# Large matmuls on ones in TensorE's pauses, a new order up to tile one, and two thirds of the normalised rows transposed by VectorE and DMAs from tile three on

## The chip, the cores and the metric

The kernel runs on one core of a Trainium2 chip. The metric is the device time of one execution in microseconds (us), as the median of several runs; lower is better. All data are float32, and each product of two float32 matrices is made of three matmuls on parts ("hi" and "lo") that TensorE takes at full rate.

## The reference

Three layers follow one another on 4 x 768 = 3072 rows of 512 values (8 heads of 64):

```python
# 1: attention in chunks of 32 rows, each over 16 rows to the left, itself, 8 to the right, and 8 memory rows
scores = scale * np.matmul(q_c, k_full.transpose(0, 1, 3, 2))
scores = scores - np.max(scores, axis=-1, keepdims=True)
a = np.exp(scores)
a = a / (np.sum(a, axis=-1, keepdims=True) + 1e-09)
out[:, :, c_start:c_end] = np.matmul(a, v_full)
# 2: a gated layer; xp is x with 4 rows of zeros ahead, the convolution has 5 taps
gate_pre += conv_w[k][None, None, :] * xp[:, k:k + S, :]
gate = 1.0 / (1.0 + np.exp(-gate_pre))
x = (gate * (x @ w_val)) @ w_out
# 3: layer norm, up to 2048, relu, down to 512, residual
xn = (x - mu) / np.sqrt(var + 1e-06) * g_ln
return x + np.maximum(xn @ w_ch1, 0.0) @ w_ch2
```

## The kernel before

**Tiles.** The rows are cut into 8 tiles of 384 (t = 0 to 7), each tile into 3 parts of 128 rows. A part is also a unit U of attention (24 in all). For tile n the stages are: scores (`qk`), softmax, probabilities times values (`pv`), convolution and gate, `val`, `project` (which gives y), moments and `normalize` (which gives `xn`, 128 rows x 512), the transpose of `xn` (`transpose_xn`: four 128x128 matmuls against the identity for each part, out of one row of the program, L583), its split into `xt_hi` (ScalarE, `round_xt`, L752) and `xt_lo` (VectorE, `xt_lo_part`, L957), and the wide layer.

**The wide layer** has 16 steps s per tile: `up(t, s)` (12 matmuls of 384 columns into z), relu and split by ScalarE (L759) and VectorE (L962), and `down(t, s)` (9 matmuls of 512 columns into acc), which PE runs one step behind `up`. Between them PE runs the work of the next tile n = t + 1: `val` in steps 6 to 9, `project` in steps 11 to 13, and in step 15, behind `up(t, 15)` and ahead of `down(t, 14)`, the 12 transposes of `xn`. Then come `down(t, 14)`, `down(t, 15)` and `up(t + 1, 0)`, which needs all three parts of `xt_hi` and `xt_lo`.

**The order** is written out by hand, engine by engine: each engine's block is a list of calls, and semaphores tie them together. An engine that waits keeps back everything behind it. SyncE (SP) issues every DMA on one queue, in the order of its list; there is a wait ahead of many of them.

**The start** (up to tile one) runs attention and gate of tile 0 with other banks and helpers: `transpose_first`, `pv_first`, `val_first`, `project_part`. Weights come in pieces of 128x512 (`load_piece`, pieces 0 to 3 of w_val, 4 to 7 of w_out, from 8 on of w_1), and ScalarE (`split_hi`), VectorE or GpSimd (`split_lo`) split each into hi and lo. w_2 is split in the same manner during tile 0 (`split_w2_hi`, `split_w2_lo`), kept in DRAM, and loaded again for each later tile (`load_w2`, 512 KB each, ring of 4). `keep_busy` is a run of 128x512 matmuls on ones, whose result nobody reads.

```python
            keep_busy(7)
            qk(0)
            keep_busy(4)
            qk(1)
```

## Time and profile before

| | us |
|---|---|
| median of 3 runs | 756.18 (755.95 to 759.35) |
| the profiled execution's own time | 757.58 |
| span of its trace | 755.8 |
| own time outside the span | 1.78 |

| engine | busy us | share |
|---|---|---|
| PE (TensorE matmuls) | 739.2 | 98% |
| DVE (VectorE) | 381.1 | 50% |
| ACT (ScalarE) | 220.8 | 29% |
| POOL (GpSimd) | 155.3 | 21% |

The span runs from the first to the last instruction; PE is busy for 739.2 us of it, so all its idle time is 16.6 us. A matmul's row in the timeline shows its own duration, but matmuls overlap: the time that one costs is the distance between the starts of two in a row. In a timeline each row stands for one or more instructions alike: its start, the time that it covers, engine, line, operation, output and inputs, count, and in brackets the idle time ahead of it with what ended it.

### The profile page before, as it was taken

The numbers are of one execution on the slowest core, as the hardware profiler recorded it, in microseconds if no ns is written. First come the engines' busy times: TensorE is split into PE (matmuls) and PEld (weight loads), VectorE is DVE, ScalarE is ACT, GpSimd is POOL, SyncE is SP. The second block draws the span as 40 slices with busy tenths as digits, with TensorE's granted clock in tenths as the row PEclk, the third lists the DMA queues.
The fourth block names the chain that finished last, engine by engine and source line by source line (L and its number), as shares of the span: only waits on it lengthen the run. The fifth ranks groups of instructions, "written<-read, shape, count | busy, mean of one in ns | idle before, by whom it ended". The sixth has DMA issues, their size and how long they took to land.

```text
span 755.8 us, 14115 instructions
## 1 busy us (share of the span) xinstructions
PE 739.2 (98%) x5915; PEld 664.1 (88%) x5915; DVE 381.1 (50%) x780; ACT 220.8 (29%) x396; POOL 155.3 (21%) x148
## 2 busy tenths in 40 slices
PE   6889999999999999999999999999999999999998
PEld 4868898899888998889988999889998989989997
DVE  5766864755356544666347652565634735123111
ACT  3766453223312323123222231213222222112110
POOL 4758445211121012110111101201011101100000
PEclk8799999999999999999999999999999999999999
DMA  7946944572244621555234632436223432224341
GB/s 234 300 135 209 329 152 169 168 250 91 85 161 140 202 86 69 184 162 170 85 119 141 202 139 84 155 119 215 87 82 105 154 112 84 86 103 160 112 139 70
DMA packets 37870, 110.56 MB, mean 146 GB/s; under 512 B 4528, under 2 KB 4656, under 8 KB 37808
## 3 DMA queue, kind: packets, MB, share of 16 engines
q1 hardware_dynamic: 37808, 109.67, 43.5%
q8 instruction: 47, 0.77, 0.4%
q14 instruction: 15, 0.12, 0.1%
HBM read 94.97 MB, written 14.68 MB: 145 GB/s over the span
## 4 chain that ended last, share of the span: by engine, by line
PE 94%; DMA 3%; DVE 1%; ACT 1%; issue 1%; POOL 1%; SPq 0%; DVEq 0%; POOLq 0%
PE acc L436 12%; PE acc L438 12%; PE acc L437 12%; PE z L436 12%; PE z L438 12%; PE z L437 12%; PE m L436 5%; PE m L438 5%; PE m L437 5%; PE m L506 2%; PE scores L454 2%; DMA v<-in_v_first 1%; PE scores L583 1%; PE scores L506 1%; DMA k<-in_k_t 1%
## 5 line engine op out<-in xcount | busy, mean ns | idle before, releaser
L962 DVE SCALAR_TENSOR_TENSOR hid_lo<-z,hid_hi 128x384 fp32r<-128x384 f32 x128 | 71.3, 557 | 275.5 <-ACT hid_hi L759 274.6
L436 PE MATMUL z<-xt_hi,w_hi 128*128 128x384 f32 x512 | 173.5, 339 | 0.9 <-DVE xt_lo L957 0.6
L438 PE MATMUL z<-xt_hi,w_lo 128*128 128x384 f32 x512 | 172.3, 336 | 0.0
L437 PE MATMUL z<-xt_lo,w_hi 128*128 128x384 f32 x512 | 172.1, 336 | 0.0
L759 ACT ACTIVATE hid_hi<-z 128x384 fp32r<-128x384 f32 x128 | 62.8, 490 | 349.5 <-PE z L438 349.5
L436 PE MATMUL acc<-w,hid_hi 128*128 128x512 f32 x384 | 152.8, 398 | 2.3 <-issue 2.3
L438 PE MATMUL acc<-w,hid_lo 128*128 128x512 f32 x384 | 151.6, 395 | 0.0
L437 PE MATMUL acc<-w,hid_hi 128*128 128x512 f32 x384 | 151.3, 394 | 0.0
L436 PEld LDWEIGHTS z<-xt_hi,w_hi 128*128 128x128 f32 x512 | 96.2, 188 | 7.5 <-DVE xt_lo L957 0.8
L437 PEld LDWEIGHTS z<-xt_lo,w_hi 128*128 128x128 f32 x512 | 96.2, 188 | 5.3
L438 PEld LDWEIGHTS z<-xt_hi,w_lo 128*128 128x128 f32 x512 | 96.2, 188 | 0.0
L438 PEld LDWEIGHTS acc<-w,hid_lo 128*128 128x128 f32 x384 | 72.0, 187 | 17.2
L436 PEld LDWEIGHTS acc<-w,hid_hi 128*128 128x128 f32 x384 | 72.0, 188 | 15.8 <-issue 2.6
L437 PEld LDWEIGHTS acc<-w,hid_hi 128*128 128x128 f32 x384 | 72.1, 188 | 12.9
L1071 POOL TENSOR_TENSOR h_lo<-gate_xn,h_hi 128x384 fp32r<-128x384 f32 x32 | 32.4, 1014 | 231.5 <-ACT h_hi L735 231.5
L928 DVE SCALAR_TENSOR_TENSOR gate_xn<-x_raw,conv,gate_xn 128x384 f32<-128x384 f32 x112 | 70.8, 632 | 3.0
L888 DVE STREAM_TRANSPOSE probs_t<-probs 32x256 f32<-32x256 f32 x160 | 69.5, 434 | 3.9 <-POOL probs L1058 1.9
L1066 POOL TENSOR_TENSOR x_lo<-x_raw,x_hi 128x512 fp32r<-128x512 f32 x24 | 30.9, 1292 | 119.1 <-ACT x_hi L710 119.1
L436 PE MATMUL m<-x_hi,wv_hi 128*128 128x384 f32 x116 | 39.2, 338 | 0.0
L438 PE MATMUL m<-x_hi,wv_lo 128*128 128x384 f32 x116 | 39.2, 338 | 0.0
L437 PE MATMUL m<-x_lo,wv_hi 128*128 128x384 f32 x116 | 38.9, 336 | 0.0
L1058 POOL TENSOR_TENSOR probs<-probs,row_inv 128x512 f32<-128x512 f32 x23 | 24.3, 1057 | 70.1 <-DVE row_inv L874 70.1
(140 smaller groups left out, 804.8 us busy)
## 6 DMA issues: line engine op xcount, KB each, us to landing
w<-w_kept SPq DMA_DIRECT2D x112, 512.0 KB, 3.3
k<-in_k_t SPq DMA_DIRECT2D x23, 384.0 KB, 6.4
w_kept<-w SPq DMA_DIRECT2D x16, 512.0 KB, 5.1
v<-in_v_w SPq DMA_DIRECT2D x20, 384.0 KB, 5.0
out_y<-y SPq DMA_DIRECT2D x24, 256.0 KB, 4.4
q<-in_q_t SPq DMA_DIRECT2D x23, 256.0 KB, 5.3
stage<-in_w SPq DMA_DIRECT2D x18, 256.0 KB, 5.0
y<-in_w SPq DMA_DIRECT2D x14, 256.0 KB, 4.5
```

The source lines that it names most:

```text
L436: pe.matmul(dst, sh, mh, start=first, stop=False)
L437: pe.matmul(dst, sh, ml, start=False, stop=False)
L438: return pe.matmul(dst, sl, mh, start=False, stop=last)
L454: last = pe.matmul(scores_of(U)[c * CHUNK:(c + 1) * CHUNK, half, base + hh * WIN:base + (hh + 1) * WIN], q_of(U)[rows, hh, c * CHUNK:(c + ...
L506: last = pe.matmul(pv_bank(U, h // 2)[part:part + D, col:col + 2 * CHUNK], v_of(U)[:, cp, h, :], probs_t[U % 2][:, cp, h, :], start=True, ...
L759: act.activation(hid_hi[j % 2][:], z[:, j % 2, 0:TILE], ACT.Relu).then_inc(hidhi_done, 1)
L888: last = dve.transpose(probs_t[U % 2][row:row + CHUNK, pair, :, col:col + CHUNK], probs_of(U)[c * CHUNK:(c + 1) * CHUNK, :, b * CHUNK:(b + ...
L928: dve.scalar_tensor_tensor(conv_acc(n, j), x_raw[:, j, k:k + TILE], conv[:, j, k:k + 1], conv_acc(n, j), ALU.mult, ALU.add).then_inc(tap_d ...
L962: dve.scalar_tensor_tensor(hid_lo[j % 2][:], z[:, j % 2, 0:TILE], 0.0, hid_hi[j % 2][:].bitcast(F32), ALU.max, ALU.subtract).then_inc(hidl ...
L1058: pool.tensor_tensor(probs_of(U), probs_of(U), inv, ALU.mult).then_inc(norm_done, 1)
L1066: pool.tensor_tensor(x_lo[:, :, cols], x_raw[:, :, HALO + g * P:HALO + (g + 1) * P], x_hi[:, :, cols].bitcast(F32), ALU.subtract).then_inc ...
L1071: pool.tensor_tensor(h_lo[:, j, :], gate(j), h_hi[:, j, :].bitcast(F32), ALU.subtract).then_inc(hlo_done, 1)
```

## The change

**The start.** `keep_busy` is called seven times more in PE's list (29 matmuls of 512 columns more). SP issues `load_v(0)` ahead of the first pieces and without the wait for `qk_in[1]`, `load_v(2)` as soon as v(0) has landed, and then weight pieces with at most two in flight; slots of the pieces change (`stage_of`). `scale_third` moves the scaling of the third unit's probabilities from GpSimd to VectorE. ScalarE rounds x of tile 0 ahead of pieces 4 and 5. `qk(3)` moves from ahead of `val_first` into the projections, `transpose_first(3)` behind them, and `pv_first(3)` behind `qk(4)`; `maxes(3)` goes behind the gates, and `exps(3)` behind the sigmoids. Part 0 of tile 0 is normalised by ScalarE (`normalize_first`, with `shift` from GpSimd), and the moments are read from acc. w_2's first piece is split ahead of unit 3's x and unit 4's scaling. `up_first` runs the first up step of a tile in another order: four products of the hi parts, four with the weight's lo part, and then, behind the wait for all of `xt_lo`, four with `xt_lo`.

```diff
+            def scale_third():
+                dve.wait_ge(inv_done, SUB)
+                dve.wait_ge(norm_done, SUB - 1)
+                inv = row_inv[:, 0, :].rearrange("p (h one) -> p h one", one=1).broadcast_to([P, H, WIN])
+                dve.tensor_tensor(probs_of(2), probs_of(2), inv, ALU.mult).then_inc(norm_done, 1)
...
+            def normalize_first():
+                act.wait_ge(shift_done, 1)
+                act.wait_ge(hlo_done, KB)
+                act.activation(xn(0), acc[0], ACT.Identity, bias=shift[:], scale=rstd[:, 0:1]).then_inc(xn_done, 1)
...
+            def up_first(t):
+                pe.wait_ge(xthi_done, SUB * (t + 1))
...
+                for k in range(KB):
+                    pe.matmul(dst, w1[0][:, k, cols], xt_hi[:, k, :], start=k == 0, stop=False)
...
+                pe.wait_ge(xtlo_done, SUB * (t + 1))
+                for k in range(KB):
+                    last = pe.matmul(dst, w1[0][:, k, cols], xt_lo[:, k, :], start=False, stop=k == KB - 1)
```

**From tile three on** (n = 2 to 7, six tiles): parts 0 and 1 of `xn` are no longer transposed by PE. Behind `normalize(n, s)` VectorE transposes each 32x32 block in place of its 128x512 part (`dve.transpose`) into `stage`; SP puts the result to DRAM with four DMAs (one for each 32 partitions, in runs of 32 floats, 128 bytes, so that the blocks come to lie in the transposed order), and gets it back with one DMA of 128x512. Part 2 is transposed by PE as before. `round_xt` and `xt_lo_part` take the parts in the order 0, 2, 1, and the first waits until `up(t, 15)` is done.

```diff
+TURNED = 2
...
+            def put_blocks(n, s):
+                sp.wait_ge(turn_done[s], n - 1)
+                wait(sp, xt_in[s], 16 * (n - 3))
+                kept = xt_kept[n % 2, s].rearrange("(b f) k (a r) -> a f k b r", b=4, a=4)
+                for a in range(4):
+                    rows = slice(a * CHUNK, (a + 1) * CHUNK)
+                    sp.dma_start(kept[a], turned(s)[rows, :].rearrange("f (k b r) -> f k b r", b=4, r=CHUNK)).then_inc(
+                        xt_out[s], 16)
+            def get_blocks(n, s):
+                sp.wait_ge(xt_out[s], 16 * 4 * (n - 1))
+                wait(sp, xtlo_done, SUB * n if n > 2 else 0)
+                sp.dma_start(stage[:, TURNED + s, :], xt_kept[n % 2, s].rearrange("p k n -> p (k n)")).then_inc(
+                    xt_in[s], 16)
...
+                    if 1 < t + 1 < NT and s == 13:
+                        put_blocks(t + 1, 1)
+                        get_blocks(t + 1, 0)
                     load_w2(NB * t + s + RING - 1)
...
+                    if 1 < t + 1 < NT and s == 12:
+                        put_blocks(t + 1, 0)
+                    if 1 < t + 1 < NT and s == 13:
+                        get_blocks(t + 1, 1)
...
+                if n > 1 and s < TURNED:
+                    dve.wait_ge(xn_done, SUB * n + s + 1)
...
+                    dve.transpose(turned(s), xn(s)).then_inc(turn_done[s], 1)
```

**PE's order in the start.** Before, from `qk(0)` to `val_first` (`m<-h_hi` is keep_busy, `64x32` is pv_first, `128x128` is transpose_first; two units' q, k, v and probabilities lie in gate_xn and y):

```order
L454 MATMUL scores<-k,q 32x64 x32
L624 MATMUL m<-h_hi 128x512 x4
L454 MATMUL z<-k,q 32x64 x32
L454 MATMUL scores<-gate_xn 32x64 x32
L468 MATMUL acc<-ident,probs 128x128 x4
L485 MATMUL z<-first_t,v 64x32 x32
L468 MATMUL acc<-ident,probs 128x128 x4
L468 MATMUL acc<-ident,y 128x128 x4
L485 MATMUL scores<-first_t,v 64x32 x32
L485 MATMUL z<-first_t,y 64x32 x32
L454 MATMUL acc<-k,q 32x64 x32
L517 MATMUL m<-x_hi,wv_hi 128x384 x4
```

The same place now:

```order
L697 MATMUL m<-h_hi 128x512 x4
L525 MATMUL acc<-ident,probs 128x128 x4
L697 MATMUL m<-h_hi 128x512 x4
L542 MATMUL z<-first_t,v 64x32 x32
L697 MATMUL m<-h_hi 128x512 x3
L525 MATMUL acc<-ident,probs 128x128 x4
L697 MATMUL m<-h_hi 128x512 x2
L525 MATMUL acc<-ident,y 128x128 x4
L542 MATMUL scores<-first_t,v 64x32 x32
L542 MATMUL z<-first_t,y 64x32 x32
L697 MATMUL m<-h_hi 128x512 x3
L574 MATMUL m<-x_hi,wv_hi 128x384 x4
```

`qk(3)` (acc<-k,q) has left this place, and each wait has matmuls on ones ahead of it.

**PE behind the last projection.** Before, up to the first `up`:

```order
L485 MATMUL m<-first_t,v 64x32 x32
L583 MATMUL z<-ident,gate_xn 128x128 x8
L583 MATMUL acc<-ident,gate_xn 128x128 x4
L454 MATMUL scores<-k,q 32x64 x32
L436 MATMUL z<-xt_hi,w_hi 128x384
```

Now:

```order
L697 MATMUL m<-h_hi 128x512 x6
L637 MATMUL z<-ident,gate_xn 128x128 x4
L525 MATMUL scores<-ident,probs 128x128 x4
L637 MATMUL z<-ident,gate_xn 128x128 x4
L637 MATMUL acc<-ident,gate_xn 128x128 x4
L511 MATMUL scores<-k,q 32x64 x32
L542 MATMUL m<-first_t,v 64x32 x32
L662 MATMUL z<-xt_hi,w_hi 128x384 x4
```

`pv_first(3)` went from the head of this stretch to its end, and `transpose_first(3)` came in.

**VectorE and SP at the end of a later tile.** VectorE before, from the normalisation of part 1 (step 13) to the first `xt_lo` (step 15):

```order
L951 TENSOR_SCALAR gate_xn<-y,mean_var,rstd 128x512
L888 STREAM_TRANSPOSE probs_t<-probs 32x8x32 x4
L962 SCALAR_TENSOR_TENSOR hid_lo<-z,hid_hi 128x384
L951 TENSOR_SCALAR gate_xn<-y,mean_var,rstd 128x512
L888 STREAM_TRANSPOSE probs_t<-probs 32x8x32 x8
L962 SCALAR_TENSOR_TENSOR hid_lo<-z,hid_hi 128x384
L957 TENSOR_TENSOR xt_lo<-m,xt_hi 128x4x128
```

VectorE now:

```order
L1066 TENSOR_SCALAR gate_xn<-y,mean_var,rstd 128x512
L1074 STREAM_TRANSPOSE stage<-gate_xn 128x512
L997 STREAM_TRANSPOSE probs_t<-probs 32x8x32 x4
L1084 SCALAR_TENSOR_TENSOR hid_lo<-z,hid_hi 128x384
L1066 TENSOR_SCALAR gate_xn<-y,mean_var,rstd 128x512
L997 STREAM_TRANSPOSE probs_t<-probs 32x8x32 x8
L1084 SCALAR_TENSOR_TENSOR hid_lo<-z,hid_hi 128x384
L1079 TENSOR_TENSOR xt_lo<-stage,xt_hi 128x4x128
```

The transpose of part 1 stands between its normalisation and the transposes of unit 3(n + 1) + 1's probabilities. SP now, where before the two loads `w_3<-w_kept` and `w_0<-w_kept` stood in a row:

```order
L390 DMA w_3<-w_kept 128x1024 [waits w2_out_3,ch2_done]
L399 DMA xt_kept<-stage 128x4x32 [waits turn_done_0]
L399 DMA xt_kept<-stage 128x4x32 x3
L399 DMA xt_kept<-stage 128x4x32 [waits turn_done_1]
L399 DMA xt_kept<-stage 128x4x32 x3
L405 DMA stage<-xt_kept 128x512 [waits xt_out_0]
L390 DMA w_0<-w_kept 128x1024 [waits w2_out_0,ch2_done]
L405 DMA stage<-xt_kept 128x512 [waits xt_out_1]
```

Ten DMAs and four kinds of waits came in; the loads of w_2 behind them wait for them.

## Rows read from the trace of the kernel before

**Rows 1.** The page: busy time, clock by slice, chain that ended last

```profile
PE 739.2 (98%) x5915; PEld 664.1 (88%) x5915; DVE 381.1 (50%) x780; ACT 220.8 (29%) x396; POOL 155.3 (21%) x148
...
PEclk8799999999999999999999999999999999999999
...
PE 94%; DMA 3%; DVE 1%; ACT 1%; issue 1%; POOL 1%; SPq 0%; DVEq 0%; POOLq 0%
```

**Rows 2.** Waits of PE: who was waited for, us in total, times, longest

```profile
PE z L485 <- DMA v<-in_v_first: 2.8, 1, 2.8
PE acc L436 <- issue: 2.3, 1, 2.3
PE m L517 <- ACT x_hi L710: 1.9, 1, 1.9
```

**Rows 3.** Stretches: us, busy time and count by engine, granted clock, DMA

```profile
10.00:15.00 5.00, 2.15 (x88) 1.75 (x75) 4.19 (x9) 2.25 (x4) 2.07 (x3) 0.65 0.78 256
...
20.00:25.00 5.00, 3.36 (x143) 2.96 (x138) 3.29 (x5) 1.82 (x4) 1.34 (x2) 0.50 0.96 340
```

**Rows 4.** Timeline of PE in the start

```profile
13.99 1.93 PE L485 MATMUL z<-first_t,v 64*64 64x32 f32 x64 [2.82 <-DMA v<-in_v_first]
...
20.25 1.93 PE L485 MATMUL z<-first_t,y 64*64 64x32 f32 x64
22.49 1.18 PE L454 MATMUL acc<-k,q 64*32 64x64 f32 x64 [0.31 <-DMA k<-in_k_t]
25.53 1.65 PE L517 MATMUL m<-x_hi,wv_hi 128*128 128x384 f32 x4 [1.86 <-ACT x_hi L710]
...
44.37 2.06 PE L485 MATMUL m<-first_t,v 64*64 64x32 f32 x64
...
50.63 0.45 PE L436 MATMUL z<-xt_hi,w_hi 128*128 128x384 f32 x1 [0.62 <-DVE xt_lo L957]
...
57.39 0.47 PE L436 MATMUL acc<-w,hid_hi 128*128 128x512 f32 x1 [2.31 <-issue]
```

**Rows 5.** Timeline of ScalarE in the start

```profile
23.15 1.29 ACT L680 ACTIVATE wo_hi<-stage 128x512 fp32r<-128x512 f32 x2 [3.30 <-DMA stage<-in_w_out]
24.35 1.13 ACT L710 ACTIVATE x_hi<-x_raw 128x512 fp32r<-128x512 f32 x2
```

**Rows 6.** Timeline of VectorE in the start

```profile
22.24 0.69 DVE L904 COPY x_raw<-z 128x512 f32<-128x512 f32 x1 [0.90 <-PE z L485]
```

**Rows 7.** Timeline of GpSimd at the first split of w_2

```profile
55.02 1.04 POOL L1058 TENSOR_TENSOR probs<-probs,row_inv 128x512 f32<-128x512 f32 x1 [1.82 <-DVE row_inv L874]
56.02 1.27 POOL L1050 TENSOR_TENSOR w<-stage,w 128x512 fp32r<-128x512 f32 x1
```

**Rows 8.** Timeline of PE at the end of tile one (n = 2)

```profile
230.84 0.60 PE L583 MATMUL m<-ident,gate_xn 128*128 128x128 f32 x4
231.27 1.04 PE L583 MATMUL scores<-ident,gate_xn 128*128 128x128 f32 x8
232.06 0.48 PE L436 MATMUL acc<-w,hid_hi 128*128 128x512 f32 x1
...
236.34 0.34 PE L436 MATMUL z<-xt_hi,w_hi 128*128 128x384 f32 x1
```

**Rows 9.** Timeline of VectorE at the same place

```profile
224.32 0.54 DVE L951 TENSOR_SCALAR gate_xn<-y,mean_var,rstd 128x512 f32<-128x512 f32 x1
224.89 1.79 DVE L888 STREAM_TRANSPOSE probs_t<-probs 32x256 f32<-32x256 f32 x4
```

**Rows 10.** DMA issues: output and input, queue, count, KB each, us to landing

```profile
w<-w_kept SPq DMA_DIRECT2D x112, 512.0 KB, 3.3
...
out_y<-y SPq DMA_DIRECT2D x24, 256.0 KB, 4.4
...
ident<-in_ident_in SPq DMA_DIRECT2D x1, 64.0 KB, 4.3
```

**Rows 11.** Timeline of SP's queue behind tile one

```profile
236.90 1.43 SPq L368 DMA_DIRECT2D out_y<-y  x3
```

More of the change, by code:

```diff
@@ L96, in norm_at, with parts_of, build @@
     return {s + 1: sub for s, sub in project_at(t).items()}
-W1_AT = {0: 2, 1: 2, 2: 1, 3: 2, 4: 1, 9: 1, 10: 2, 11: 1}
+TURNED = 2
+def parts_of(n):
+    return (0, 1, 2) if n < 2 else (0, 2, 1)
+W1_AT = {0: 1, 1: 2, 2: 1, 3: 2, 4: 2, 8: 1, 9: 2, 10: 1}
 assert EARLY + sum(W1_AT.values()) == PIECES
-def build(nc, q_t, k_t, v_first, v_w, w_val, w_out, w_1, w_2, conv_t, g_t, ident_in, w2_kept, out):
+def build(nc, q_t, k_t, v_first, v_w, w_val, w_out, w_1, w_2, conv_t, g_t, ident_in, w2_kept, xt_kept, out):
     ctx = ExitStack()
@@ L400, in _ @@
             load_w2_raw(3)
-            for n in range(EARLY, EARLY + SUB):
+            for n in range(EARLY + 1, EARLY + SUB):
                 load_piece(n)
-            load_w2_raw(0)
-            load_w2_raw(1)
             load_qk(5)
@@ L597, in up @@
                 last.then_inc(ch1_done, 1)
+            def up_first(t):
+                pe.wait_ge(xthi_done, SUB * (t + 1))
+                cols, dst = slice(0, P), z[:, 0, 0:TILE]
+                if t == 0:
+                    pe.wait_ge(xtlo_done, 1)
+                    pe.wait_ge(w_hi_done, EARLY)
+                for k in range(KB):
+                    pe.matmul(dst, w1[0][:, k, cols], xt_hi[:, k, :], start=k == 0, stop=False)
+                if t == 0:
+                    lo_wait(pe, EARLY - 1)
+                for k in range(KB):
+                    pe.matmul(dst, w1[1][:, k, cols], xt_hi[:, k, :], start=False, stop=False)
+                pe.wait_ge(xtlo_done, SUB * (t + 1))
+                for k in range(KB):
+                    last = pe.matmul(dst, w1[0][:, k, cols], xt_lo[:, k, :], start=False, stop=k == KB - 1)
+                last.then_inc(ch1_done, 1)
             def down(t, j):
@@ L618, in down, with keep_busy @@
                     last.then_inc(ch2_done, 1)
-            def keep_busy(count):
+            def keep_busy(count, width=512):
                 ones = h_hi[:, :, :].rearrange("p k n -> p (k n)")
                 for _ in range(count):
-                    pe.matmul(m1[:, :], ones[:, 0:P], ones[:, P:P + 512], start=True, stop=True)
+                    pe.matmul(m1[:, 0:width], ones[:, 0:P], ones[:, P:P + width], start=True, stop=True)
             pe.wait_ge(ones_done, 1)
@@ L654, in _ @@
                 for s in range(NB):
-                    up(t, s)
+                    if s == 0:
+                        up_first(t)
+                    else:
+                        up(t, s)
                     for U in pv_at(t).get(s, []):
@@ L665, in _ @@
                         if s == NB - 1:
-                            for sub in range(SUB):
+                            for sub in range(TURNED if n > 1 else 0, SUB):
                                 transpose_xn(n, sub)
@@ L716, in first_tap @@
                     act.wait_ge(halo_done, n + 1)
-                    wait(act, xt_done, SUB * n)
+                    wait(act, xt_done, xt_transposed(n))
+                    for s in range(TURNED):
+                        wait(act, turn_done[s], n - 2)
                     if n == 0:
@@ L828, in _ @@
                     if s == NB - 1:
-                        for sub in range(SUB):
+                        for sub in parts_of(n):
                             round_xt(n, sub)
@@ L989, in _ @@
             apply_gate(0, 3)
+            maxes(3)
+            moments(0, 0)
+            negate_mean()
             inverses(3)
-            halo(1)
-            moments(0, 0)
             moments(0, 1)
-            normalize(0, 0)
             moments(0, 2)
@@ L999, in _ @@
                 xt_lo_part(0, s)
+            maxes(4)
             x_to_sbuf(3)
-            maxes(4)
-            inverses(4)
+            halo(1)
+            inverses(FIRST)
             for t in range(NT):
```

177 lines of the change are left out of this document (114 added, 63 removed).

## The prediction

> **What bounds the kernel now.** I read the page first. PE is busy for 739.2 of 755.8 us and the chain that ended last is PE for 94% [rows 1], so from the second tile on only work taken off PE, or an idle time newly put in, can move the end. PE's idle time is 16.6 us in all. The waits of PE say where: v by DMA 2.8, an unnamed one ahead of the first down step 2.3, ScalarE's x_hi 1.9 us, all once each [rows 2], all in the start. Then the stretches: from 10 to 15 us the granted clock is 0.65 with PE busy for only 2.15 of 5 us, and from 20 to 25 it is 0.50, the lower of its two levels (1.2 of 2.4 GHz) [rows 3]; behind the second of 40 slices the clock is 9 tenths or more throughout [rows 1]. So there are two questions: what the start gives, and whether the tile ends, which have no idle time now, keep it so when a DMA stands in them.
>
> **Tile ends: what comes off PE.** At the end of tile one, eight transposes start at 231.27 and the next matmul at 232.06: 0.79 us for eight. All twelve, with the four from 230.84, take 1.22 us [rows 8]. The rows' own durations (0.27 us each) overlap and are not their price. From n = 2 on eight of the twelve go, in six tiles: 6 x 0.79 = **4.7 us**. Tile n = 1 keeps its twelve. Bounds: 4.0, if filling the array behind the switch of shapes takes some of it, and 5.5. Nothing hides this gain, since PE runs without a gap there.
>
> **Tile ends: what is put in.** The price is zero as long as part 1 comes back in time; part 0 is a step earlier. The time table, with the clock of tile one [rows 8, 9]:
> - Deadline. up(t+1, 0) starts at 236.34, and with 0.79 less in front at 235.55. All xt_hi must be there by then; xt_hi and xt_lo take 0.6 and 0.7 us (ScalarE's two x_hi of the same size take 1.13 [rows 5]). For hi, part 1 must have landed at 234.9. For lo, up_first puts eight matmuls in front (the 24 of two up steps in the start lie between 50.63 and 57.39 - 2.31 = 55.08, 0.185 each [rows 4]), so 1.5 us later, less the 0.7: that is not tighter than hi.
> - Turned. Part 1 is normalised at 224.32 + 0.54 = 224.86. A transpose of 256 columns on 32 partitions takes 1.79 / 4 = 0.45 us in the row behind; for 512 columns on 128 partitions I take twice that, 0.9 us, if the four bands of partitions run side by side. If they don't, it is 3.6. So 225.8.
> - Put. Four issues on SP at 0.48 each (three stores in 1.43 [rows 11]) end at 227.7, the last one begins at 227.2. The only 64 KB transfer in the trace took 4.3 us to land, with the queue full [rows 10]: 231.5. Below that, take 512 KB in 3.3 us and 256 KB in 4.4 as signs that most of a landing doesn't go by size: 2.5 us, so 229.7. No row shows a transfer in runs of 128 bytes, and this is the term that I know least.
> - Get. 256 KB, between 2.6 (below the 3.3 of 512 KB) and 3.3: landed between 232.4 and 234.9. I take 233.6, **1.3 us ahead of the deadline**. The upper end meets it exactly.
>
> What is queued behind these waits: on SP the loads of w_2 for steps 0 and 1 of the next tile, some 3 us later than now; they take 3.3 us [rows 10] and the first is wanted by down(t+1, 0) more than 4 us behind 236.34, so nobody waits. On VectorE 0.9 us each in steps 12 and 13 ahead of the probabilities' transposes and the relu's lo part; VectorE is busy half of the time [rows 1], and down(14) wants that relu only behind up(15). ScalarE now takes the parts in the order 0, 2, 1, so part 2 isn't kept back by part 1. Price of all of it: 0.
>
> The Trainium skill, page "VectorE: DVE Perf Modes", section "The three transpose paths", warns that a plain DMA copy whose access pattern does the transposing is 19 times slower than the crossbar transpose. Here the 32x32 blocks are turned before the DMA and the DMA only places whole runs of 32 floats, so I don't apply the factor; it stands among the rivals, and no run so far shows such a transfer. By the factor the return would be late by many us in every tile, and without it the return is where the rows put it.
>
> **The start, up to val_first** (25.53 us [rows 4]). (a) v(0) is waited for until 13.99. It is now issued about 1.4 us earlier, without the wait for q and k of unit 1 and ahead of the pieces. Between 12.0 and 13.99; I take 12.9. The pause is filled with matmuls on ones, which end by then. (b) From there to the end of pv_first(2), at 20.25 + 1.93 = 22.18, PE transposes at the low clock; at the high one, with v(2) issued at v(0)'s landing, the end comes at about 20.6. The pv's themselves gain nothing: 64 matmuls take 1.93 us at the low clock and 2.06 at 44.37 at the high one. (c) From 22.18 to 25.53 ScalarE rounded two pieces of w_out for which it had waited 3.30 us, and only then x [rows 5]. They now come behind x: a copy of x by VectorE (0.69 [rows 6]) and one x_hi (0.6) remain, some 1.5 us with handovers, and qk(3), 1.18 us, is gone from there. So val_first at 22.1: **-3.4 us**, between -1.4 (only c) and -4.5. If the clock is up, the first 12 matmuls save another 1.5 us, but VectorE's convolutions then set the pace anyway, so I count that as nothing.
>
> **From val_first to the first up** (50.63). The chain convolution, gate, h_lo runs on VectorE and GpSimd and moves with (a) to (c). But qk(3) (about 0.9 us at the high clock) now lies inside the projections; maxes(3) (two passes over 512 columns, at the 0.69 of [rows 6] 1.4 us) lies ahead of the moments on VectorE; and pv_first(3), 2.06 us, which filled PE at 44.37 while the moments ran, now stands behind the last transpose and qk(4), on the path. Against it, part 0 is normalised by ScalarE and the moments don't wait for y's copy. Laid out from these durations, up starts at 48.3: 1.1 of the 3.4 us is **given back**. Bounds 0 and 2.5.
>
> **The first down step.** It waited 2.31 us until 57.39 [rows 4]: GpSimd scaled unit 4's probabilities from 55.02 and split w_2's first piece from 56.02 to 57.29 [rows 7], which is the release that the wait doesn't name. The split now goes first, by 4 us or so, and ScalarE loads the exponentials' table in the gates' stretch already. What is late next is VectorE's relu_lo(0) behind inverses(4), and it is ready about 1 us before the second up ends. **-2.3 us**, between 0 and -2.3.
>
> **Sum.** -3.4 + 1.1 - 2.3 - 4.7 = -9.3 us. Against the profiled execution's own 757.58 that is 748.3; it lies 1.4 above the median of the runs, 756.18, so the median comes to 746.9. With every term at its good end it is 756.18 - 4.5 - 2.3 - 5.5 = 743.9, at its bad end without a late return 756.18 - 1.4 + 2.5 - 4.0 = 753.3.
>
> **Rivals.**
> 1. The blocks come back late (the slower side). For: the upper end of my own time table stands at the deadline, the 128-byte runs have no row, and the wait would come six times. Against: 1.3 us of room. Each us beyond the deadline costs 6; the change becomes slower than before when part 1 lands 9.3 / 6 = 1.55 us behind 234.9. If a put takes 4 us longer than I take, the lateness is 2.7, and the time 746.9 + 16.2 = 763. If only 2 us longer, 0.7 late, 751.
> 2. The copy in small runs is slow outright. If the four puts don't overlap and each takes the 4.3 us of the 64 KB row, the last lands at 225.8 + 17.2 = 243.0, the get at 246.3, 11.4 late: 746.9 + 68 = 815. The skill's rule above would be this case or worse. For: no such row. Against: three stores issued in 1.43 us land in 4.4 each [rows 10, 11], so they do overlap.
> 3. The start doesn't move: v's landing, the pieces with only two in flight or VectorE's chain take back what the new order frees, and only the 4.7 and part of the 2.3 stay. Time 756.2 - 4.7 - 1 = 750.5. For: the DMA engines' share is 0.78 from 10 to 15 us and 0.96 from 20 to 25 [rows 3], so earlier issues may only queue. Against: ScalarE's wait for the pieces is plainly out of the way of x.
> 4. TensorE's matmuls on ones stand in the way: 29 of them, 0.2 to 0.45 us each by the clock, ahead of work that is ready. At worst 3 us of the start, 750: the same range as 3.
>
> **Chances.** Forecast 0.62; rival 1 0.20, of it 0.12 slight (up to 1.5 us of lateness, 747 to 756) and 0.08 more; rival 2 0.03; rivals 3 and 4 together 0.15. What a measurement of this kernel can tell from no change is about 0.5%, 3.8 us: faster is below 752.4, slower above 760.0. Faster: 0.62 x 0.98 + 0.15 x 0.8 + 0.12 x 0.4, 0.77. Slower: 0.03 + 0.06, 0.09. Same: 0.14. The range, 743.5 to 756.5, takes in the good ends, the start that doesn't move and the slight lateness; outside lie the worse latenesses and little else.
>
> **What would show it.** In the profile after: 48 transposes of xn by PE instead of 8 x 12 = 96, 4 in a row at the tile ends from n = 2 on; no idle time of PE on xt_hi or xt_lo there (rival 1 shows it six times, on a DMA into stage); the landing of xt_kept<-stage below 4.3 us and of stage<-xt_kept below 3.3; one VectorE transpose of 128x512 at 0.9 us. In the start: granted clock 1.00 from 10 to 25 us, val_first at 22, the first up at 48.3, no wait of 2.3 ahead of the first down. The prediction is wrong if part 1 lands behind the deadline, or if the first up starts later than 50.

## The result, and the profile after

| | before | after |
|---|---|---|
| median of 7 runs each | 757.89 us (755.95 to 759.49) | 752.25 us (750.55 to 754.42) |
| ratio after to before | | 0.9926 [0.9913, 0.9940] |
| profiled execution, own time | 757.58 | 751.23 |
| span of its trace | 755.8 | 749.4 |

The change makes the kernel 5.6 us faster, 0.7%. The forecast was 9.3 us faster and 746.9 us; the direction and the range hold, and the size is 3.7 us too large. The other 1.7 us between 746.9 and 752.25 are the median of the kernel before: with more runs it is 757.89 and not 756.18.

The page of the kernel after, its engines and granted clock, answers to [rows 1]. Where the clock was low in the first two of the 40 slices before (8 and 7 tenths), it is now 9 tenths or more throughout:

```profile
PE 739.6 (99%) x5892; PEld 662.1 (88%) x5892; DVE 389.7 (52%) x793; ACT 222.8 (30%) x397; POOL 155.3 (21%) x148
...
PEclk9999999999999999999999999999999999999999
...
DMA packets 64945, 116.88 MB, mean 156 GB/s; under 512 B 30065, under 2 KB 30193, under 8 KB 64881
```

The waits of PE, in total, times, longest one, answer to [rows 2]. The longest ones of before are gone or smaller: the DMA of v (2.8), the unnamed one ahead of the first down step (2.3), x_hi (1.9, now 0.6):

```profile
PE m L697 <- DVE h_hi L936: 1.7, 1, 1.7
PE scores L542 <- issue: 0.9, 1, 0.9
PE acc L491 <- POOL h_lo L1196: 0.8, 2, 0.6
PE m L574 <- ACT x_hi L795: 0.6, 1, 0.6
```

The stretches of the start (length, then busy time of PE, PEld, DVE, ACT and POOL with counts, granted clock, DMA share, GB/s) answer to [rows 3]: 1.00 where 0.65 and 0.50 stood.

```profile
10.00:15.00 5.00, 5.00 (x143) 4.08 (x128) 4.68 (x11) 2.79 (x5) 2.47 (x3) 1.00 0.99 361
15.00:20.00 5.00, 3.94 (x137) 3.13 (x136) 3.60 (x4) 2.77 (x6) 3.67 (x3) 1.00 0.64 201
20.00:25.00 5.00, 4.43 (x41) 3.91 (x34) 4.58 (x7) 4.55 (x7) 4.31 (x4) 1.00 0.38 129
```

PE in the start (start, us, line, operation) answers to [rows 4]: pv_first(0) at 13.11, val_first at 21.72 instead of 25.53, the first up at 48.59 instead of 50.63, and the first down at 52.93 with no wait, instead of 57.39.

```profile
13.11 1.27 PE L542 MATMUL z<-first_t,v 64*64 64x32 f32 x64
...
21.72 0.97 PE L574 MATMUL m<-x_hi,wv_hi 128*128 128x384 f32 x4 [0.57 <-ACT x_hi L795]
...
48.59 0.97 PE L662 MATMUL z<-xt_hi,w_hi 128*128 128x384 f32 x4
...
52.93 0.39 PE L491 MATMUL acc<-w,hid_hi 128*128 128x512 f32 x1
```

PE at the end of tile one answers to [rows 8]. Four transposes and not twelve: from the first of them to the next matmul 0.35 us, where it was 1.22, so 0.87 less.

```profile
226.82 0.60 PE L637 MATMUL scores<-ident,gate_xn 128*128 128x128 f32 x4
227.17 0.48 PE L491 MATMUL acc<-w,hid_hi 128*128 128x512 f32 x1
...
231.45 0.87 PE L662 MATMUL z<-xt_hi,w_hi 128*128 128x384 f32 x4
```

The way of part 1 there, first SyncE (the issues of two puts and of the gets), then ScalarE, then VectorE, answers to [rows 5, 9, 11]:

```profile
214.77 9.41 SPq L399 DMA_DIRECT2D xt_kept<-stage  x8
224.23 0.62 SPq L405 DMA_DIRECT2D stage<-xt_kept  x1
224.94 0.39 SPq L390 DMA_DIRECT2D w<-w_kept  x1
225.73 0.32 SPq L405 DMA_DIRECT2D stage<-xt_kept  x1
```

```profile
227.41 0.63 ACT L850 ACTIVATE xt_hi<-stage 128x512 fp32r<-128x512 f32 x1
227.93 0.59 ACT L850 ACTIVATE xt_hi<-scores 128x512 fp32r<-128x512 f32 x1
229.99 0.63 ACT L850 ACTIVATE xt_hi<-stage 128x512 fp32r<-128x512 f32 x1 [1.47 <-DMA stage<-xt_kept]
```

```profile
220.28 0.54 DVE L1066 TENSOR_SCALAR gate_xn<-y,mean_var,rstd 128x512 f32<-128x512 f32 x1
220.85 0.71 DVE L1074 STREAM_TRANSPOSE stage<-gate_xn 128x512 f32<-128x512 f32 x1
```

Part 1 is there at 229.99 and must be there at 231.45 - 0.63 = 230.8: 0.8 us of room. The DMA issues (KB each, median us to landing; the second line mixes part 0's gets, 3.0 to 3.5 us, with part 1's, 4.0 to 4.4):

```profile
xt_kept<-stage SPq DMA_DIRECT2D x48, 64.0 KB, 2.5
stage<-xt_kept SPq DMA_DIRECT2D x12, 256.0 KB, 3.7
```

**Where the gain is, by checkpoints.** The first matmul of `down(t, 14)`, right behind the transposes, marks each tile end:

| behind tile | before | after | difference |
|---|---|---|---|
| 0 | 141.52 | 137.07 | -4.45 |
| 1 | 232.06 | 227.17 | -4.89 |
| 2 | 322.61 | 317.22 | -5.39 |
| 3 | 413.15 | 407.27 | -5.88 |
| 4 | 503.73 | 497.33 | -6.40 |
| 5 | 594.27 | 587.41 | -6.86 |
| 6 | 681.30 | 673.95 | -7.35 |

The start gives 4.45 us, as forecast (4.6). But a tile gives only 0.48 us, though 0.87 us of transposes left it and PE waits nowhere in it. The rest, 0.4 us a tile, must lie in matmuls that are as many as before and yet take longer. In the trace of before an up step (first matmul of `up` to the first matmul of what follows) takes 2.09 us. In that of after, 58 of the 104 ordinary ones (those that no work of the attention follows) take 2.11 or more, and their mean is 2.104. Two neighbours, one of either kind:

```profile
692.94 0.34 PE L491 MATMUL z<-xt_hi,w_hi 128*128 128x384 f32 x1
...
695.02 0.39 PE L491 MATMUL acc<-w,hid_hi 128*128 128x512 f32 x1
...
697.11 0.34 PE L491 MATMUL z<-xt_hi,w_hi 128*128 128x384 f32 x1
...
699.24 0.39 PE L491 MATMUL acc<-w,hid_hi 128*128 128x512 f32 x1
```

The first takes 2.08, the second 2.13. Over the whole tile that begins at 227.17, summed from start to start, the 192 matmuls of `up` take 33.99 us and in the same tile of before 33.70: 0.29 of the missing 0.38. The other 0.08 stand in the 36 matmuls of `project` (8.27 and 8.19). It is not chance: from the second tile to the seventh the steps s = 2, 4, 6 to 9 and 15 are slow in each tile, and in the last tile every odd step. The prediction has no term for that.

Behind the last row of the table another 1.0 us is given back, so that the two spans differ by 6.35 us and not by 7.35. 0.34 of it are slow up steps of the last tile. The other 0.66 us come behind the last matmul: it starts at 745.13 of 749.4 us now and at 752.14 of 755.8 before, and the last store of y lands 3.86 us behind that start and no longer 3.20. Seven of the eight kernels here that have both halves of the change show this (4.2 to 4.3 us from the last matmul's start to the end); e6 and all kernels without one of the halves have 3.7. What causes it is open.

### The profile page after: what moved, and what is told of

Same layout as the page of the kernel before. It is cut to its first block, busy times and chain, and to the rows that moved or that the text cites. A ratio compares the mean times of both kernels' runs of the same rounds, so it can differ in the third digit from the quotient of the medians.

```text
span 749.4 us, 14179 instructions
## 1 busy us (share of the span) xinstructions
PE 739.6 (99%) x5892; PEld 662.1 (88%) x5892; DVE 389.7 (52%) x793; ACT 222.8 (30%) x397; POOL 155.3 (21%) x148
## 2 busy tenths in 40 slices
DMA packets 64945, 116.88 MB, mean 156 GB/s; under 512 B 30065, under 2 KB 30193, under 8 KB 64881
## 4 chain that ended last, share of the span: by engine, by line
PE 95%; DVE 2%; DMA 1%; issue 0%; ACT 0%; POOL 0%; SPq 0%
PE acc L491 12%; PE acc L493 12%; PE acc L492 12%; PE z L491 11%; PE z L493 11%; PE z L492 11%; PE m L493 5%; PE m L492 5%; PE m L491 5%; PE scores L511 2%; PE m L563 2%; PE z L662 1%; PE z L666 1%; PE z L669 1%; PE scores L563 1%; DMA gate_xn<-in_k_t 1%
## 5 line engine op out<-in xcount | busy, mean ns | idle before, releaser
L491 PE MATMUL z<-xt_hi,w_hi 128*128 128x384 f32 x480 | 162.7, 339 | 0.0
L493 PE MATMUL z<-xt_hi,w_lo 128*128 128x384 f32 x480 | 161.9, 337 | 0.0
L492 PE MATMUL z<-xt_lo,w_hi 128*128 128x384 f32 x480 | 161.7, 337 | 0.0
L491 PEld LDWEIGHTS z<-xt_hi,w_hi 128*128 128x128 f32 x480 | 90.1, 188 | 5.6
L492 PEld LDWEIGHTS z<-xt_lo,w_hi 128*128 128x128 f32 x480 | 90.1, 188 | 5.1
L493 PEld LDWEIGHTS z<-xt_hi,w_lo 128*128 128x128 f32 x480 | 90.1, 188 | 0.0
```

The costliest lines, as they stand in the source:

```text
L491: pe.matmul(dst, sh, mh, start=first, stop=False)
L492: pe.matmul(dst, sh, ml, start=False, stop=False)
L493: return pe.matmul(dst, sl, mh, start=False, stop=last)
```

## The experiments

**The address of xt_hi.** The change allocates two one-column tensors, `neg_mean` and `shift`, ahead of `xt_hi`. Each takes 32 bytes of a partition, so that `xt_hi`, which the up steps stream, begins at byte 208,544 and no longer at 208,480 (32 and 96 beyond a multiple of 128). `xt_lo`, the four hid tensors and all others behind it move by the same 64 bytes. Experiment e1_addresses is the kernel after with these two at the end:

```
-        neg_mean = sb("neg_mean", [P, 1])
-        shift = sb("shift", [P, 1])
...
+        neg_mean = sb("neg_mean", [P, 1])
+        shift = sb("shift", [P, 1])
```

> The changed kernel with the two new one-column tensors neg_mean and shift allocated last, so that xt_hi, xt_lo and the hid tensors lie at the addresses that they have in the kernel before. Nothing else differs. In the trace of the changed kernel, some up steps take 2.12 us where every one took 2.09 before (matmuls 0.1765 apart instead of 0.1736), about 0.4 us in each tile. If the addresses do that, the steps return to 2.09 and the time falls by 2.5 to 3 us, to a ratio of about 0.989 to the kernel before. If they don't, ratio and steps stay as in the changed kernel, 0.9926.

Measured: 749.85 us, ratio 0.9903 [0.9879, 0.9927], span 747.7. No up step of 104 takes 2.11; their mean is 2.0885. Two neighbours in its trace:

```profile
691.50 0.34 PE L491 MATMUL z<-xt_hi,w_hi 128*128 128x384 f32 x1
...
693.59 0.39 PE L491 MATMUL acc<-w,hid_hi 128*128 128x512 f32 x1
...
695.67 0.34 PE L491 MATMUL z<-xt_hi,w_hi 128*128 128x384 f32 x1
...
697.76 0.39 PE L491 MATMUL acc<-w,hid_hi 128*128 128x512 f32 x1
```

Its interval overlaps that of the kernel after. The other direction settles it: e10_before_moved is the kernel before with nothing but a tensor of 64 bytes, which nobody uses, ahead of `xt_hi`.

```
+        spare = sb("spare", [P, 16])
```

> The kernel before with a spare tensor of 64 bytes ahead of xt_hi, and nothing else: xt_hi, xt_lo and all behind them move from the addresses of before to those that they have in the changed kernel. In the run with neg_mean and shift allocated last no up step took over 2.11 us, against 58 of 104 in the changed kernel. If the address is the whole cause, more than half of the up steps here take 2.12 and the time rises by 0.4 us a tile, 2.5 to 3.5 us, a ratio of 1.003 to 1.005. If it takes the address together with the new order, all steps stay at 2.09 and the ratio is 1.000.

Measured: 760.65 us, 1.0036 [1.0023, 1.0049], 2.7 us slower, by one line that does no work. 55 of its 102 ordinary up steps take 2.11 or more (mean 2.1029), a quick and a slow one side by side:

```profile
703.92 0.34 PE L437 MATMUL z<-xt_hi,w_hi 128*128 128x384 f32 x1
...
706.01 0.39 PE L437 MATMUL acc<-w,hid_hi 128*128 128x512 f32 x1
...
708.10 0.34 PE L437 MATMUL z<-xt_hi,w_hi 128*128 128x384 f32 x1
...
710.22 0.39 PE L437 MATMUL acc<-w,hid_hi 128*128 128x512 f32 x1
```

The slow steps are those that are slow in the kernel after. So the addresses alone cost 2.7 us on the kernel before, and on the kernel after 1.7 us by the two ratios. By the traces it is 3.0: about 0.38 in each of six tiles and 0.3 in the first and the last (e1's matmuls of `up` take 33.71 us in the second tile, those of `project` 8.19). Which of the moved tensors does it is not separated. It can't be only that TensorE reads a moved operand: `project` is slower too (8.32 us in e10), and none of its operands has moved. Why only half of the steps suffer is open.

**Each half alone.** e2_start_only keeps the new start and sets the turned parts to none; e3_tiles_only is the kernel before, with its own start and addresses, plus the turned parts.

```
-TURNED = 2
+TURNED = 0
...
-    return (0, 1, 2) if n < 2 else (0, 2, 1)
+    return (0, 1, 2)
```

> The changed kernel with all transposes of xn back on PE (no turning, no blocks to DRAM and back), in all tiles; the new start and up_first stay. If the terms simply add, the start gives what the traces differ by at the end of tile 0, 4.45 us (141.52 against 137.07 for the first matmul behind the transposes), minus whatever slower up steps cost: 4.0 to 4.5 us, ratio 0.9945. If the slow up steps come with the new start or up_first, they are here as well and the gain is 1.5 to 2 us, ratio 0.9975. If they come from the turned blocks, every up step here is 2.09.

Of e3, beside the kernel before:

```
+                    if 1 < t + 1 < NT and s == 12:
+                        put_blocks(t + 1, 0)
...
-                            for sub in range(SUB):
+                            for sub in range(TURNED if n > 1 else 0, SUB):
```

> The kernel before with only the tile ends changed: parts 0 and 1 turned by VectorE and sent through DRAM from n = 2 on, PE transposes part 2. Start and up steps are those of before, without up_first. In the changed kernel PE saves 0.87 us at each of six tile ends and waits nowhere there: 5.2 us if the up steps stay at 2.09 (ratio 0.993), 2.9 us if the slow up steps come from the turned blocks (ratio 0.996). Part 1's xt_lo was ready 0.1 us ahead of the next tile's first up, so without up_first a wait of up to 0.2 us a tile may show.

Measured: e2 757.01 us, 0.9988 [0.9975, 1.0000]; e3 759.51 us, 1.0025 [1.0010, 1.0040]. Alone, the start gains 0.9 us, hardly clear of the noise, and the turned parts cost 1.9 us, though the whole gains 0.7%. e2 has the new addresses (57 slow up steps); e3 has the old ones and no slow step. Its PE waits behind the first tile are these (total, times, longest):

```profile
PE scores L496 <- issue: 2.1, 2, 1.2
PE z L478 <- DVE xt_lo L1013: 1.0, 2, 0.8
```

Three causes can be seen: parts that come back late (1.0); pauses inside a qk, in the middle of a row of equal tiny matmuls, which no semaphore ends (2.1); and a first tile that is 1.6 us longer than that of before, which in this execution is the clock. From 55 to 60 us, behind the wait of 2.3 ahead of the first down step, the granted clock is 0.66, where before has 1.00 behind the same wait, and the matmuls of that down step follow each other every 0.43 us and not every 0.23. Where it waits for nothing its tile takes 89.68 us instead of 90.54, the 0.87 of the transposes in full.

e14_start_addresses is e2 with the addresses of e1, and so the start alone:

```
 TURNED = 0
...
-        neg_mean = sb("neg_mean", [P, 1])
-        shift = sb("shift", [P, 1])
...
+        neg_mean = sb("neg_mean", [P, 1])
+        shift = sb("shift", [P, 1])
```

> The new start and up_first alone (all transposes of xn on PE), with neg_mean and shift allocated last, so that xt_hi lies where it does in the kernel before. The same without that move of addresses was at 0.9988, 0.9 us. The address alone cost the kernel before 0.0036, 2.7 us. If both just add, this is at 0.9952, 3.6 us shorter than before, and the start has its predicted size of about 4.6 us less one stall; the tile ends then account for the rest of 0.9858. If it stays at 0.998 or above, the start is worth little by itself and gains only together with the turned blocks.

Measured: 754.44 us, 0.9940 [0.9920, 0.9961]: 4.5 us faster than before, where e2 gained 0.9. The two intervals don't touch, which shows the cost of the address once more (here 3.6 us, with wide bounds). Its trace has no slow up step, but one of the pauses inside a qk, in a tile that is 1.4 us longer than its neighbours (the trace of the kernel after has no such tile), and a granted clock of 0.87 from 50 to 55 us:

```profile
379.56 0.32 PE L511 MATMUL scores<-k,q 64*32 64x64 f32 x9 [1.20 <-issue]
```

**The pauses.** Does their place depend on how many instructions stand ahead? e9_before_shifted is the kernel before with 20 tiny matmuls on ones, 64 columns wide, in a pause of its start, where PE waits for v in any case:

```
+            keep_busy(20, 64)
```

> The kernel before with 20 small matmuls on ones (64 columns) between the first transpose_first and the first pv_first, where PE waits 2.8 us for v. They cost nothing there; they only move all later PE instructions by 40 places in PE's stream. Three of the experiments so far showed stalls of 0.9 to 1.4 us that nothing released, in the middle of a qk of a later tile, two of them in the same two tiles, and the traces of before and of the changed kernel none. If such stalls depend on where an instruction lies in the stream, they show here, and the ratio is 1.001 to 1.004. If they are chance, or come from the blocks' DMAs, the time is within 0.5 us of before.

Measured: 760.62 us, 1.0034 [1.0021, 1.0048], 2.6 us slower. Its first up starts at 50.81 (before 50.63), so the 20 matmuls themselves cost next to nothing there. The span is 3.0 us longer, in two pieces. A later qk pauses, in a tile that takes 91.71 us and not 90.57:

```profile
385.51 0.31 PE L454 MATMUL scores<-k,q 64*32 64x64 f32 x5 [0.89 <-issue]
```

And its first tile is 1.6 us longer, 92.51 instead of 90.89. That is the clock again, behind the same wait of 2.3 us as in e3. The stretch in e9, two matmuls of its first down step, and the stretch in before:

```profile
55.00:60.00 5.00, 2.67 (x8) 1.97 (x7) 4.14 (x11) 4.43 (x8) 4.79 (x5) 0.76 0.03 8
...
58.08 0.63 PE L437 MATMUL acc<-w,hid_hi 128*128 128x512 f32 x1
58.51 0.63 PE L438 MATMUL acc<-w,hid_lo 128*128 128x512 f32 x1
...
55.00:60.00 5.00, 2.69 (x13) 2.24 (x13) 4.14 (x10) 4.25 (x8) 4.98 (x5) 1.00 0.07 11
```

So of the 3.0 us between the two traces only the 1.1 of the pause can speak for the place in the stream; the 1.6 are a clock that falls behind that wait in some executions and not in others. Such a lower clock costs the kernel before too: 25 of its 69 repeats have a mean granted clock of 0.986 and take 759.1 us on average, 22 have 0.989 and take 757.9, 17 have 0.991 and take 756.9. The timed 2.6 us are not this clock, for over its eleven executions e9 has a mean clock of 0.9905 and before, measured with it, 0.9889. So that the place in the stream costs something is shown by the timed runs; the one trace shows 1.1 of it as a pause, and where the rest lies is open.

What the pauses are, the traces show further. Beside the queue of the data (q1) they record one for instructions:

```profile
q8 instruction: 47, 0.77, 0.4%
```

These are 47 transfers of 16 KB, one in 16 us on average. Behind 200 us the traces of all kernels have eleven pauses that no semaphore or engine in the trace ends, of 0.16 to 1.41 us (nine inside a qk, two inside an up step, those of e1 and e12). Each of the eleven ends between 2.2 and 2.7 us after the start of one of these transfers. So it is likely that PE waits there for its instructions; no experiment isolates it. What decides in which kernels the transfer comes too late is open; e9 has one such pause where before has none, and that is one trace of each.

**The matmuls on ones.** The kernel after has 36 of them and the kernel before 11. So the change adds 25, and not 29 as the text ahead of the prediction, the prediction and two expectations have it: the four that stood ahead of qk(1) are among the 29. e4_no_ones is the kernel after with the 11 of before.

```
-            keep_busy(3)
+            keep_busy(4)
             qk(1)
-            keep_busy(4)
```

> The changed kernel without the 29 added matmuls on ones; everything else in its new order. Theory one, by the trace of before: the granted clock falls to 0.50 again between 12 and 27 us, the transposes and the first matmuls of val_first run at half speed, and the start is 1 to 2 us longer (ratio 0.994 to 0.995). Theory two: pv_first and the waits set the start, VectorE's chain takes the rest, and the time stays within 0.5 us of the changed kernel (0.9926). Theory three, the ones stand in the way: 0.5 to 1 us shorter.

Measured: 754.97 us, 0.9958 [0.9940, 0.9975], 2.4 us slower than the kernel after. But its first up comes only 0.76 later (49.35), and it has two pauses in a qk that the kernel after lacks (1.14 and 0.89). So e12_small_ones keeps all instructions of e1 at their places and makes 26 of the 36 only 16 columns wide:

```
-            keep_busy(4)
+            keep_busy(4, 16)
```

> The changed kernel with the addresses of before, in which 26 of the 29 added matmuls on ones are 16 columns wide instead of 512. All later PE instructions keep their place in the stream, which the run without the ones did not (it was 2.4 us slower than the changed kernel by the timed runs, 3.8 by the traces, with stalls of 1.14 and 0.89 us in later tiles that nothing released). If the clock is what the ones give, the granted clock is 0.50 again from about 12 us, the first up starts 0.8 us later and the time is 0.5 to 1 us longer than at 0.9903 (0.991 to 0.992). If the wide ones are worth as much as the whole difference of that run, it is 2.4 us or more (0.9935).

Measured: 750.9 us, 0.9904 [0.9887, 0.9921], beside e1's 0.9903; by the medians it is 1.1 us above e1 (749.85). Yet the granted clock is at its lower level in these stretches of the start:

```profile
15.00:20.00 5.00, 5.00 (x85) 4.54 (x80) 3.16 (x5) 2.66 (x5) 3.42 (x4) 0.50 0.70 247
20.00:25.00 5.00, 4.29 (x84) 4.10 (x81) 2.92 (x5) 2.69 (x6) 3.46 (x3) 0.50 0.50 140
```

The first up of this trace is at 51.88, 3.5 us behind e1's. The profiled execution's own 753.92 is also the slowest of its six runs, so the trace overstates the loss; it has two of the pauses as well (0.86 and 0.84). That wide ones hold the clock up is shown; what this is worth lies between 0 and the 3 us that the two intervals leave, and stays open.

**The order inside up(t+1, 0).** e5_plain_up is e1 with the ordinary `up` at s = 0.

```
-                    if s == 0:
-                        up_first(t)
-                    else:
-                        up(t, s)
+                    up(t, s)
```

> The changed kernel with the addresses of before (as in the earlier run at ratio 0.9903) and with every tile's first up step in the old order of matmuls, so it waits for all of xt_lo before it starts. In the changed kernel's trace part 1's xt_lo was ready at 231.34 and the first up started at 231.45: theory one, the order of up_first has next to no worth at the tile ends, 0.1 to 0.3 us each when the block is late, and at most 1 us at the first tile: 0.5 to 2 us longer, ratio 0.991 to 0.993. Theory two, up_first hides a return that is late in most executions: 4 us or more longer, ratio 0.996.

Measured: 750.1 us, 0.9893 [0.9871, 0.9915]; e1 has 0.9903. Three of its tile ends now wait for xt_lo (0.56, 0.56 and 0.16), where e1 waited once, 0.43, for xt_hi. The new order of matmuls moves a wait and is worth nothing that can be measured.

**A late return.** e6_late is e1 with every block put twice, first to a place that nobody reads, so that the get waits for eight puts.

```
+                for twice in (2, 0):
...
-                sp.wait_ge(xt_out[s], 16 * 4 * (n - 1))
+                sp.wait_ge(xt_out[s], 16 * 8 * (n - 1))
```

> The changed kernel with the addresses of before and every block put to DRAM twice (the first time to a spare place), which delays the return of part 1 by four more issues of 0.63 us and their bytes. Part 1 landed 0.86 us ahead of the deadline in the trace of the changed kernel. If the room is what the trace shows, the return is 2.5 - 0.86 = 1.7 us late or more and the price is 6 times that, 10 us or more, shown as a wait of xt_hi on a DMA at six tile ends: ratio 1.003 or above. If there is more room than that, the time hardly changes (0.9903).

Measured: 766.81 us, 1.0122 [1.0090, 1.0153], 16.6 us above the ratio of e1. PE waits at six tile ends:

```profile
PE z L663 <- ACT xt_hi L851: 12.6, 6, 3.0
```

That is rival 1 made real: what is late at a tile end is paid six times, and 12.6 of the 16.6 us stand openly as waits. A part of the rest is the clock: behind three of the six waits the granted clock is 0.66 in the next stretch (325 to 330, 420 to 425, 693 to 698), where e1 has 1.00.

**Room for the return.** In the rows of after, the get of part 1 (225.73) is issued right behind a load of w_2 of 512 KB (224.94) and takes 4.26 us. e11_w2_behind is e1 with this one load issued behind the get:

```
-                    load_w2(NB * t + s + RING - 1)
+                    turning = 1 < t + 1 < NT and s == 13
+                    if not turning:
+                        load_w2(NB * t + s + RING - 1)
...
                         get_blocks(t + 1, 1)
+                        load_w2(NB * t + s + RING - 1)
```

> The changed kernel with the addresses of before, and the load of w_2 for the next tile's step 0, which SP issued between the two gets of blocks, issued behind the second get. In the traces part 1 lands 4.2 us behind its issue with these 512 KB ahead of it, part 0 in 3.2, and PE waited for xt_hi or xt_lo at one to three of six tile ends by 0.2 to 0.6 us. Theory one: part 1 lands 1 us or more earlier, no tile end waits any more, 0.5 to 1.5 us shorter than the run at 0.9903 (0.9883 to 0.9896). Theory two: the waits are rare and the gain is lost in the spread (0.990).

Measured: 747.52 us, 0.9858 [0.9840, 0.9877]. This is the fastest kernel here, 10.8 us below before and about 5 below after. In its trace part 1's gets land in 3.0 to 3.9 us (in e1 3.9 to 5.1), part 1 is there at 229.07 with the up behind it at 230.84, 1.1 us of room, and every tile from the second to the sixth takes 89.7 us:

```profile
229.07 0.63 ACT L853 ACTIVATE xt_hi<-stage 128x512 fp32r<-128x512 f32 x1 [1.17 <-DMA stage<-xt_kept]
```

```profile
226.22 0.60 PE L640 MATMUL scores<-ident,gate_xn 128*128 128x128 f32 x4
226.57 0.48 PE L494 MATMUL acc<-w,hid_hi 128*128 128x512 f32 x1
...
230.84 0.87 PE L665 MATMUL z<-xt_hi,w_hi 128*128 128x384 f32 x4
```

In e1 two of these tiles take 90.4. Ahead of one a late part shows on PE; in the other, 0.24 us are a late part and 0.43 one of the pauses (0.16 of it shows as idle), inside an up step. The late part:

```profile
410.49 0.97 PE L662 MATMUL z<-xt_hi,w_hi 128*128 128x384 f32 x4 [0.43 <-ACT xt_hi L850]
```

The load that went behind is needed far later; PE has no wait for it. How much the order is worth is less certain than that it is worth something: 3.4 us by the ratios, whose intervals just fail to touch (0.9877 and 0.9879), 2.3 by the medians, 1.2 by the two spans. One of e1's six executions, 754.33 at a clock of 0.995, makes most of the difference between ratio and median.

**The first down step.** e13_old_split is e1 with the split of w_2's first piece back behind unit 4's work, on ScalarE and GpSimd.

```
-            split_w2_hi(0)
...
+                        if s == 0:
+                            split_w2_hi(0)
```

> The changed kernel with the addresses of before, with the split of w_2's first piece back where it was: on ScalarE behind relu_hi(0), on GpSimd behind unit 4's scaling. The prediction gave this placement the whole wait of 2.31 us ahead of the first down step. By the changed kernel's trace GpSimd ends unit 4's scaling at 52.4 and would have the piece split at 53.7, when down now starts at 52.93: then this placement is worth only 0.8 us (0.9913), and the rest of the 2.31 comes from the exponentials of unit 4, whose table is loaded already and which run ahead of x. If the placement is worth all of it, 2.3 us (0.9933).

Measured: 749.69 us, 0.9892 [0.9869, 0.9914], the same as e1. Of the wait of 2.3 only 0.75 comes back:

```profile
55.90 0.47 PE L491 MATMUL acc<-w,hid_hi 128*128 128x512 f32 x1 [0.75 <-issue]
```

## Why the prediction was right in its direction and too large in its size

| term | predicted us | us in the trace of after | us by timed runs |
|---|---|---|---|
| start, with the first down step | -4.6 | -4.8 (-4.45 with the slow steps of tile 0) | -4.5 (e14) |
| eight transposes off PE, six tiles | -4.7 | -5.2 (0.87 each) | |
| late returns | 0 | 0 | in e1 +2.3 to +3.4 (beside e11) |
| addresses | not in the sum | +3.0 | +2.7 (e10), +1.7 (after beside e1), +3.6 (e2 beside e14) |
| last store lands later | not in the sum | +0.7 | no run |
| sum | -9.3 | -6.3 | -5.6 |

The trace accounts for itself (757.58 to 751.23 is 6.35). The median gains 0.7 us less, since the profiled execution of after is 1.0 us below its median and that of before 0.3 below. Late returns in other executions would fit that; no trace shows them. The last column does not add up, because each pair of runs also differs in pauses and clock: e14's trace has a pause and a lower clock that the kernel after does not have, so its 4.5 is rather too small.

- **The missing term.** The step that failed is the one by which the parts of the change were counted: only instructions and DMAs had a price. The allocation was read as free. e10 alone, one unused tensor, shows 2.7 us, as large as half of the gain. That is most of the 3.7 us by which the forecast was too large.
- **"Price of all of it: 0" at the tile ends.** It failed by its size. The time table gave part 1 1.3 us of room; the trace has 0.8. Turning took less than thought (0.71 us, not 0.9), the puts landed in the 2.5 taken, but the issues came every 0.65 us and not every 0.48, and the get took 4.3 from its issue to ScalarE's start, for I let it run as if alone, 2.6 to 3.3, though a load of 512 KB stands right ahead of it in SyncE's list. In the traced execution of after the room was still enough and the price 0. With so little room some tile ends are late in e1, e3 and e5; e11, which takes away only that load from ahead of the get, has the tile ends' gain in full. That the order on the queue costs e1 something is shown by e11's time and by its equal tiles; the one trace of e1 shows some 1.0 us of late parts, so what the timed runs give beyond that is known by its cure and not by its rows.
- **The transposes.** The term was too small by 0.5 us: eight of twelve were priced at 0.79, but the four that stay take 0.35 and not 0.43.
- **The start.** Each of its points came within 0.4 us: pv_first(0) at 13.1 (12.9), val_first at 21.7 (22.1), the first up at 48.6 (48.3). Single traces scatter here by 1 us (before 50.63, e3 with the same start 49.66), so this agreement is partly luck, and the timed 4.5 of e14 bears the sum and not the single points.
- **The wrong reason in a right number.** That the wait of 2.3 ahead of the first down would go was right. I gave it to the place of w_2's split; e13 puts the split back and gets 0.75 back. What the rest goes to, the earlier exponentials of unit 4 or the table loaded in good time, was not taken apart. The wait could also cost more than its 2.3 us: in the traces of e3 and e9 the lower clock behind it adds 1.6.
- **Matmuls of pv_first at the higher clock.** I said that they gain nothing (1.93 at the low clock); the row at 13.11 shows 1.27 for 64. The row at 45.80 of the same trace, also at the higher clock, takes 2.05, so a single row could not carry that reading.
- **Rival 1** (blocks late, six times the lateness) was real in small: none in the trace of after, slight in those of e1, e3 and e5, and its slope is seen in e6, with some of the clock on top.
- **Rival 2** fell. The puts in runs of 128 bytes, 30,065 packets under 512 B, land in 2.5 us. The Trainium skill, page "VectorE: DVE Perf Modes", section "The three transpose paths", gives a factor of 19, against the crossbar transpose, for a copy that transposes by its strides with a large innermost destination stride; here the blocks are turned by VectorE and the DMA only places whole runs, and the trace shows nothing of that factor.
- **Rivals 3 and 4** fell: the start moved by its full sum, and the added ones are no burden (e4, without them, is 2.4 us slower; e12, with narrow ones, is not faster than e1).

## What to carry to other kernels

Give addresses a line in the sum: where a change allocates anything ahead of an operand that most of the matmuls stream, compare that operand's address with the old one, and put new small tensors at the end. When a transfer goes out and back against a deadline that nothing covers, write down what stands ahead of each of its issues on the queue and move what is not urgent behind; here this was worth 2 to 3 us by the timed runs. Before a difference of 1 or 2 us is given to an edit, compare the granted clock of the same stretch in both traces: here 1.6 us of the difference between two pairs of traces were a clock that fell behind a wait that both kernels had. And when a kernel is cut in two to find which half gains, keep addresses and the instructions' places alike in both, or the halves won't add up: here they read 0.9988 and 1.0025 for a whole of 0.9926.

## What the runs showed of the hardware that was not expected

- With the streamed operands and what lies behind them 64 bytes further, a 384-column matmul takes 0.1765 instead of 0.1736 us in about half of the up steps (2.12 and 2.08 us for 12), the same steps in each tile, and `project`'s matmuls take 8.32 instead of 8.19 us a tile (e10): 0.36% of this kernel's time.
- Twenty matmuls that cost next to nothing where they stand, in a pause of the start, make the kernel 0.34% slower (e9). PE pauses for 0.2 to 1.4 us in rows of matmuls with no semaphore to wait for, and each of the eleven such pauses behind 200 us ends 2.2 to 2.7 us after the start of a 16 KB transfer on the instruction queue.
- Behind one and the same wait of 2.3 us the granted clock fell in two traces (0.66 in e3 and 0.76 in e9 from 55 to 60 us) and stayed at 1.00 in two others (before and e10). Where it falls, nine matmuls of 512 columns take 3.7 us instead of 2.2.
- A put of 64 KB in runs of 128 bytes lands in 2.5 us (2.1 to 4.0). A get of 256 KB in whole rows lands in 3.0 to 3.5 us when no load stands right ahead (part 0's, after) and in 4.0 to 4.4 when a load of 512 KB does (part 1's). So most of a landing does not go by size. The Trainium skill, page "DMA: Bandwidth & Descriptors", section "Latency and other measured facts", says that the round trip to the target memory dominates a fixed cost of about 2 us. A fixed part of that size fits these rows; what it consists of they don't show.
